# Chunked linear attention with pairs inside blocks of four as one product, and a later split of x

## The edit

The levels 2 and 1 and the diagonal product are taken out. In their place, for each place s (0 to 3) in a block of four, the queries at that place meet a copy of the keys scaled by the power of w that belongs to the distance, and by u at distance 0: ACT writes these keys into `k_mix` in four instructions per group, PE makes 32 products (`quad`), and DVE merges all of them with one predicated copy. The scaled keys of all five levels left have two buffers each. The scaled queries of level 4 move from ACT to DVE, in one instruction, and POOL no longer scales keys. The state is held as 48 columns for each pair of heads and is updated by one DVE instruction in place of two; its product with the queries is made for each head. Of x, only block 0 is split during attention; the split of blocks 1 to 5 moves into the first unit of the dense layers. Some tiles lie elsewhere. The diff, cut:

```diff
...
-LEVELS = [64, 32, 16, 8, 4, 2, 1]
+LEVELS = [64, 32, 16, 8, 4]
+QUAD = 4
 NL = len(LEVELS)
 HC = C // 2
 POOL_LEVELS = 4
 ACT_LEVELS = 3
-LATE = NL - POOL_LEVELS - 1
-K_LEVELS = NL - 2
-LATE_OPS = LEVELS[POOL_LEVELS:NL - 1]
+PREDS = NL - ACT_LEVELS
 MASKS = (NL - ACT_LEVELS) * HC // 2
 RING = 4
-START = 2 * RING
+START = 2 * NL
...
+QW = TB + QUAD
...
-        state = sb("state", [128, Q, B, C])
-        x_raw = sb("x_raw", [128, KT, TB])
+        state = sb("state", [128, Q, B, D])
+        r_late = sb("r_late", [128, B, 2, C // 2])
+        k_sc += [sb(f"k_sc{i}", [128, B, C]) for i in range(RING, 2 * NL)]
...
+        def distance(d):
+            run = k_mix[:, d * (QW - 1):QUAD * QW - d]
+            return run.rearrange("p (w m s) -> p w m s", w=QUAD - d, s=QUAD)[:, :, 0:TB // QUAD, 0]
...
+            nc.gpsimd.memset(k_mix[:, :], 0.0).then_inc(cleared, 1)
             nc.gpsimd.memset(state[:, :, :, :], 0.0).then_inc(cleared, 1)
+            for t in k_sc[NL:]:
+                nc.gpsimd.memset(t[:, :, :], 0.0).then_inc(cleared, 1)
...
-                b = LEVELS[K_LEVELS]
-                pool.wait_ge(level_done, START + NL * (4 * c + q) - NL + K_LEVELS + 1)
-                halves = [a.rearrange("p (n t i) -> p n t i", t=2, i=b)[:, :, 0, :]
-                          for a in (k_late[0:PR, :, :].rearrange("p a c -> p (a c)"), g[0:PR, K_T, :])]
-                nc.gpsimd.tensor_tensor(halves[0], halves[1],
-                                        pw_dn[0:PR, q, C - b:C].unsqueeze(1).broadcast_to([PR, TB // (2 * b), b]),
-                                        ALU.mult).then_inc(k_late_done, 1)
...
-            def late_r(c, q, i):
+            def mix_k(c, q):
                 c, q = c + q // Q, q % Q
                 act.wait_ge(rk_in[q % 2], 16 * (2 * c + q // 2 + 1))
-                act.wait_ge(level_done, START + NL * (4 * c + q - 1) + POOL_LEVELS + i + 1)
-                b = LEVELS[POOL_LEVELS + i]
-                src = by_head(q).rearrange("p a h (n t i) -> p (a h n) t i", t=2, i=b)[:, :, 1, :]
-                dst = r_late[i][:, :, :, :].rearrange("p a h (n i) -> p (a h n) i", i=b)
-                for p in range(b):
-                    nc.scalar.activation(dst[:, :, p], src[:, :, p], ACT.Copy,
-                                         scale=pw_up[:, q, p:p + 1] if p else 1.0).then_inc(r_late_done, 1)
-            def bonus_k(c, q):
-                c, q = c + q // Q, q % Q
-                act.wait_ge(rk_in[q % 2], 16 * (2 * c + q // 2 + 1))
-                act.wait_ge(diag_done, 4 * c + q)
-                nc.scalar.activation(ku[:, :, :].rearrange("p a c -> p (a c)"), rk[q % 2][:, K_T, :], ACT.Copy,
-                                     scale=wu_sb[:, 1, q:q + 1]).then_inc(ku_done, 1)
+                act.wait_ge(quad_done, 4 * c + q)
+                tokens = rk[q % 2][:, K_T, :].rearrange("p (m s) -> p s m", s=QUAD)
+                for d, scale in enumerate((wu_sb[:, 1, q:q + 1], 1.0, pw_up[:, q, 1:2], pw_up[:, q, 2:3])):
+                    nc.scalar.activation(distance(d), tokens[:, 0:QUAD - d, :], ACT.Copy,
+                                         scale=scale).then_inc(mix_done, 1)
...
-                    if first and k == FT:
-                        for tile in range(KT):
-                            split_x(NC - 1, tile)
                     act.wait_ge(h_up, t + 1)
                     act.wait_ge(h_down, t + 1)
                     nc.scalar.activation(h_hi[k % HB][:, :], ps[:, k % 2, :], ACT.Relu).then_inc(relu_hi, 1)
                     weights_between(u, k, first)
+                    if first and k // FT < NC - 1 and k % FT < KT:
+                        split_x(k // FT + 1, k % FT)
...
             def scale_k(c, q, levels):
                 c, q = c + q // Q, q % Q
                 dve.wait_ge(rk_in[q % 2], 16 * (2 * c + q // 2 + 1))
                 for lev in levels:
-                    b, n = LEVELS[lev], K_LEVELS * q + lev
+                    b = LEVELS[lev]
                     view = lambda a: a.rearrange("p (n t i) -> p n t i", t=2, i=b)[:, :, 0, :]
-                    dve.wait_ge(level_done, used(c, q, lev, K_LEVELS))
+                    dve.wait_ge(level_done, START + NL * (4 * c + q - 2) + lev + 1)
                     nc.vector.tensor_tensor(
-                        view(k_sc[n % RING][0:PR, :, :].rearrange("p a c -> p (a c)")),
+                        view(k_sc[q % 2 * NL + lev][0:PR, :, :].rearrange("p a c -> p (a c)")),
                         view(rk[q % 2][0:PR, K_T, :]),
                         pw_dn[0:PR, q, C - b:C].unsqueeze(1).broadcast_to([PR, TB // (2 * b), b]),
                         ALU.mult).then_inc(k_scaled, 1)
+            def late_r(c, q):
+                c, q = c + q // Q, q % Q
+                dve.wait_ge(rk_in[q % 2], 16 * (2 * c + q // 2 + 1))
+                dve.wait_ge(level_done, START + NL * (4 * c + q))
+                b = LEVELS[POOL_LEVELS]
+                src = by_head(q).rearrange("p a h (n t i) -> p (a h n) t i", t=2, i=b)[:, :, 1, :]
+                dst = r_late[:, :, :, :].rearrange("p a h (n i) -> p (a h n) i", i=b)
+                pw = pw_up[:, q, 0:b].unsqueeze(1).broadcast_to([128, TB // b, b])
+                nc.vector.tensor_tensor(dst, src, pw, ALU.mult).then_inc(r_late_done, 1)
...
-                dve.wait_ge(merged_act, sum(ACT_COPIES) * (4 * c + q + 1))
-                dve.wait_ge(diag_done, 4 * c + q + 1)
-                dve.sem_inc(passed_dve, 1)
-                nc.vector.copy_predicated(
-                    half[:, :, :], mask_sb[:, MASKS:].unsqueeze(1).broadcast_to([128, 2 * B, HC]),
-                    ps_d.rearrange("p (h i) -> p h i", i=HC)).then_inc(merged_diag, 1)
+                dve.wait_ge(merged_act, COPIES + COPIES * (4 * c + q + 1))
                 for lev in range(ACT_LEVELS, NL):
-                    if more and lev > ACT_LEVELS:
-                        scale_k(c, q + 1, [lev - ACT_LEVELS - 1])
                     b, n = LEVELS[lev], NL * q + lev
                     dst = half[:, :, :].rearrange("p h (n t i) -> p h n t i", t=2, i=b)[:, :, :, 1, :]
                     first = (lev - ACT_LEVELS) * HC // 2
                     scores = ps[:, n % RING, 0:2 * C].rearrange("p (h n i) -> p h n i", h=2 * B, i=b)
                     if lev > ACT_LEVELS:
-                        dve.wait_ge(merged_dve, RING + 4 * (4 * c + q) + lev - ACT_LEVELS)
-                    else:
-                        dve.wait_ge(merged_diag, 4 * c + q + 1)
-                    dve.wait_ge(level_done, START + NL * Q * c + n + 1)
+                        dve.wait_ge(merged_dve, PREDS + PREDS * (4 * c + q) + lev - ACT_LEVELS)
+                    dve.wait_ge(level_done, START + NL * (4 * c + q) + lev + 1)
                     dve.sem_inc(passed_dve, 1)
                     nc.vector.copy_predicated(
                         dst, mask.unsqueeze(1).broadcast_to([128, 2 * B, HC // (2 * b), b]),
                         scores).then_inc(merged_dve, 1)
+                    if more:
+                        scale_k(c, q + 1, [lev - ACT_LEVELS])
+                dve.wait_ge(merged_dve, PREDS + PREDS * (4 * c + q + 1))
+                dve.wait_ge(quad_done, 4 * c + q + 1)
+                dve.sem_inc(passed_dve, 1)
+                nc.vector.copy_predicated(
+                    half[:, :, :], mask_sb[:, MASKS:].unsqueeze(1).broadcast_to([128, 2 * B, HC]),
+                    ps_d.rearrange("p (h i) -> p h i", i=HC)).then_inc(merged_quad, 1)
                 if more:
-                    scale_k(c, q + 1, [NL - ACT_LEVELS - 1])
+                    scale_k(c, q + 1, range(PREDS, NL))
+                    late_r(c, q + 1)
             def new_state(c, q):
                 dve.wait_ge(st_done, 2 + 4 * c + q + 1)
-                for par in range(2):
-                    rows, cols = slice(par * HP, par * HP + D), slice(par * HP, par * HP + D)
-                    s = state[rows, q, :, cols]
-                    nc.vector.scalar_tensor_tensor(
-                        s, s, w_sq[rows, 7, q:q + 1], ps_s[rows, :].rearrange("p (a e) -> p a e", a=B)[:, :, cols],
-                        ALU.mult, ALU.add).then_inc(state_new, 1)
+                nc.vector.scalar_tensor_tensor(
+                    state[0:PR, q, :, :], state[0:PR, q, :, :], w_sq[0:PR, 7, q:q + 1],
+                    ps_s[0:PR, 0:B * D].rearrange("p (a e) -> p a e", a=B), ALU.mult, ALU.add).then_inc(state_new, 1)
...
-            def diagonal(c, q):
+            pe.wait_ge(cleared, 2 + NL)
+            pe.wait_ge(cleared_dve, NL)
+            def quad(c, q):
                 group = 4 * c + q
-                pe.wait_ge(ku_done, group + 1)
-                pe.wait_ge(merged_diag, group)
-                for a in range(B):
-                    for j in range(2):
-                        rows = slice(j * HC, (j + 1) * HC)
-                        last = nc.tensor.matmul(ps_d[rows, a * C:(a + 1) * C], ku[:, a, rows], by_head(q)[:, a, :, rows],
```

(156 more changed lines are left out.)

8 lines of the change are left out of this document (1 added, 7 removed).

## The program it belongs to

```python
# r, k, v: [4, 8, 768, 48] float32; w, u: [8, 48]
for t in range(768):                       # attention
    kv = einsum('bhd,bhe->bhde', k[:, :, t], v[:, :, t])
    y[:, :, t] = einsum('bhd,bhde->bhe', r[:, :, t], state + u * kv)
    state = w * state + kv
x = y as [3072 tokens, 384]
p = domain_probs / (sum + 1e-9)
x = sum over 4 experts of p[:, e] * (relu(x @ w1[e]) @ w2[e])   # 384 -> 1024 -> 384
h = x @ w_in                                                   # 384 -> 2048
out = (h * cos(h)) @ w_out
```

## Where the time went without the edit

| | |
|---|---|
| median of 3 executions (lowest, highest) | 1460.43 us (1458.86, 1460.71) |
| the profiled execution, its span | 1462.7 us, 1460.9 us |
| PE, PEld busy | 1408.9 us (96%), 1135.3 us (78%) |
| DVE busy | 892.7 us (61%) |
| ACT, POOL busy | 653.7 us (45%), 434.7 us (30%) |

### One profiled run, no edit

One profiled execution on the slowest core, in us unless ns is written; L12 is line 12 of the kernel. 1 busy time (PEld: TensorE's weight loads), 2 busy tenths in 40 slices (PEclk: granted clock), 3 DMA queues, 4 the chain that ended last, 5 costly groups with the idle time before them and its releaser, 6 DMA issues.

```text
span 1460.9 us, 25021 instructions
## 1 busy us (share of the span) xinstructions
PE 1408.9 (96%) x8982; PEld 1135.3 (78%) x8982; DVE 892.7 (61%) x1063; ACT 653.7 (45%) x1207; POOL 434.7 (30%) x321
## 2 busy tenths in 40 slices
PE   7788888999999999999999999999999999999998
PEld 5676666788888888888888888888878888888886
DVE  8989997334433334333343333434499989899887
ACT  6788887211111111111111111112377777777675
POOL 6778886210110110101101101101054344344332
PEclk9899999999999999999999999999999999999999
DMA  4455554101020110110111101101100001000011
GB/s 185 162 194 182 175 178 138 49 36 36 16 62 17 36 36 14 43 36 14 36 36 27 52 14 36 36 22 36 29 0 22 22 1 37 7 22 0 13 53 65
DMA packets 24119, 79.40 MB, mean 54 GB/s; under 512 B 3984, under 2 KB 4112, under 8 KB 21008
## 3 DMA queue, kind: packets, MB, share of 16 engines
q1 hardware_dynamic: 23936, 78.91, 16.1%
q10 hardware_dynamic: 144, 0.00, 0.0%
HBM read 69.41 MB, written 4.77 MB: 51 GB/s over the span
## 4 chain that ended last, share of the span: by engine, by line
PE 88%; DVE 6%; issue 4%; ACT 1%; DVEq 0%; POOL 0%; POOLq 0%; ACTq 0%
PE ps L1039 41%; PE ps L1049 40%; PE ps L994 3%; DVE k_sc L714 2%; PE ps L1012 2%; DVE a_half L753 1%; PE ps L1016 1%; DVE state L766 1%; DVE a_half L735 1%; PE ps L946 0%; PE ps L981 0%; DVE dp_sum L695 0%; DVE r_st L725 0%; PE ps L1029 0%; ACT a_half L532 0%
## 5 line engine op out<-in xcount | busy, mean ns | idle before, releaser
L1039 PE MATMUL ps<-x_hi,w_split 128*128 (+1 forms) x1728 | 589.4, 395 | 1.9 <-DVE h_lo L785 1.9
L1049 PE MATMUL ps<-h_hi,w_split 128*128 128x512 f32 x1728 | 581.7, 390 | 3.2 <-POOL h_lo L443 3.2
L785 DVE SCALAR_TENSOR_TENSOR h_lo<-ps,h_hi 128x512 fp32r<-128x512 f32 x192 | 132.8, 692 | 495.3 <-ACT h_hi L606 495.1
L606 ACT ACTIVATE h_hi<-ps 128x512 fp32r<-128x512 f32 x192 | 114.7, 598 | 643.1 <-PE ps L1039 643.1
L1049 PEld LDWEIGHTS ps<-h_hi,w_split 128*128 128x128 f32 x1728 | 324.5, 188 | 81.7 <-POOL h_lo L443 6.5
L1039 PEld LDWEIGHTS ps<-x_hi,w_split 128*128 128x128 f32 x1728 | 324.2, 188 | 80.1 <-DVE h_lo L785 2.2
L1039 PE MATMUL ps<-x_lo,w_split 128*128 (+1 forms) x864 | 341.0, 395 | 0.0
L1049 PE MATMUL ps<-h_lo,w_split 128*128 128x512 f32 x864 | 339.6, 393 | 0.0
L407 POOL TENSOR_TENSOR w_split<-w_raw,w_split 128x512 f32 (+1 forms) x72 | 101.9, 1417 | 698.4 <-ACT w_split L553 698.4
L443 POOL TENSOR_TENSOR h_lo<-h_ang,h_hi 128x512 fp32r<-128x512 f32 x96 | 126.3, 1316 | 263.7 <-ACT h_hi L628 263.7
L1039 PEld LDWEIGHTS ps<-x_lo,w_split 128*128 128x128 f32 x864 | 162.2, 188 | 37.8
(11 more groups left out here) (76 smaller groups left out, 1101.7 us busy)
## 6 DMA issues: line engine op xcount, KB each, us to landing
rk<-rk_groups SPq DMA_DIRECT2D x24, 1280.0 KB, 5.5
p_bc<-p_rows SPq DMA_DIRECT2D x48, 256.0 KB, 3.2
w_raw<-w_up SPq DMA_DIRECT2D x12, 768.0 KB, 5.1
w_raw<-w_dn SPq DMA_DIRECT2D x12, 768.0 KB, 5.5
vv<-v_groups SPq DMA_DIRECT2D x24, 256.0 KB, 3.6
out<-acc SPq DMA_DIRECT2D x5, 768.0 KB, 3.8
x_raw<-y_sb SPq DMA_DIRECT2D x36, 96.0 KB, 2.4
x_raw<-y_sb SPq DMA_DIRECT2D x12, 64.0 KB, 2.0
```

The lines of the kernel that those rows point to most:

```text
L606: nc.scalar.activation(h_hi[k % HB][:, :], ps[:, k % 2, :], ACT.Relu).then_inc(relu_hi, 1)
L785: nc.vector.scalar_tensor_tensor(h_lo[k % HB][:, :], ps[:, k % 2, :], 0.0, h_hi[k % HB][:, :].bitcast(F32), ALU.max, ALU.subtract).then_in ...
L1039: last = nc.tensor.matmul(ps[:, k % 2, :], up(parity, w, i, k % FT), x[:, i, ds(col, TB)], start=i == 0 and n == 0, stop=i == KT - 1 and n ...
L1049: last = nc.tensor.matmul(ps_acc[half][:, m, :], down(parity, w, ft, m), h[k % HB][:, :], start=ft == 0 and n == 0, stop=ft == FT - 1 and ...
```

## Timing with the edit

Change in run time: -2.7%.

The kernel after took 1421.0 us (median of 4 executions, 1419.7 to 1422.0) against 1460.6 us of the kernel before beside it: a ratio of 0.973, 95% interval 0.971 to 0.974. In the profiled execution the span is 1417.9 us and was 1460.9 us.

What follows compares the result with a forecast made beforehand. DVE was taken to set the attention's pace, with DVE-POOL exclusion and PE limiting the gain: a group from about 9.5 to 8.7 us, 24 x 0.8, about 19 us less. Forecast 1441 us, 1429 to 1453 in 8 cases of 10.

Steps and rivals of the forecast that it cites:

- the move of tiles: Placing some tiles at other addresses; the prediction gave no time for it and counted a gain only in the attention.
- The attention, forecast at 24 x 0.8 = 19 us: Each of 24 attention groups was to fall from about 9.5 to 8.7 us, about 19 us in all.
- What DVE sheds, about 2.4 us a group: Attention: two predicated copies (2 x 0.73 us), one state update (about 0.42) and usually a split of x (0.68) leave DVE.
- the new query scaling: Attention, on DVE: one added scaling of queries per group, priced at 0.7 to 1.6 us.
- That DVE's scalings and POOL's instructions hold each other up: Attention: key scalings and POOL's instructions exclude each other, six of the former sharing a group with five of POOL's.
- its serial 8.5 us: Attention: time per group of the key scalings and POOL's instructions, which cannot overlap, put near 8.5 us.
- That 64 loads for the short products take 2 us: Attention, on PE: the new product's 64 loads should take 2 us, about what the removed products took, so no gain.
- That the fifteen splits of x hide in the first dense unit: Dense layers: the fifteen splits moved into the first unit should hide behind PE.

## Looking back

### Why the prediction missed: half of the gain was in the layout

The main cause of the measured 39.6 us is in two parts of about equal size. In the dense layers, which fill 83% of the time, nine up products fell from 2.10 to 2.04 us and nine down products from 2.06 to 2.04, 288 times each, because tiles were moved: with that layout alone the kernel before fell from 1458.5 to 1443.0 us, and from the first dense product to the end it takes 1193.3 us, as the kernel after does (1193.2), in place of 1213.7. For the up products the cause is the distance between the addresses of x and the weights, which now start at the same address modulo 512 bytes (as far as the runs separate it: the hidden tiles moved with the weights in each). In the attention the first dense product came 22.5 us earlier; the largest part of this that was tried alone is the key scaling taken off POOL, which took the kernel before with the new layout from 1443.0 to 1427.3 us.

- *The step that failed: the move of tiles was given no price.* The sum held only the attention. The term left out measured 13 to 19 us by the medians and 20.5 us in the profiled executions, and 1441 less 20 is the 1421 us that was measured. The profile of before held a sign: nine up products took 2.10 us and nine down products 2.06 us, on one clock and with the same number of columns; the addresses of their operands are among the few things that differ.
- *The attention, forecast at 24 x 0.8 = 19 us: near in size, in part by luck.* The start of the dense layers moved by 22.5 us. A group after was put at 8.7 us and measured 8.72 over the whole attention and 8.53 in a quiet stretch. But before it was 9.91, where the prediction had taken 9.5, so a group fell by 1.19 us and the 23 steps from the first group to the last by 27.5 us. Of this 5 us were lost at the ends, which the prediction did not count: the first query scaling for the state comes 1 us later, and the dense layers begin 8.8 us after the last one, where it was 4.8 us.
- *What DVE sheds, about 2.4 us a group, less 0.7 to 1.6 for the new query scaling: the terms were right, but not as a reason.* The new scaling took 0.68 us. But DVE's busy time holds its waits for POOL: without the two predicated copies (1.46 us a group) the kernel before with the new layout fell by only 6.7 us, 0.28 us a group. Its key scalings grew from 1.05 to 1.14 us on the mean, and DVE's idle time from 3.6 to 8.2 of 100 us. In the kernel after a key scaling takes 1.18 us.
- *That DVE's scalings and POOL's instructions hold each other up: right, and worth more than forecast.* The prediction priced the 0.8 us taken off POOL only inside its serial 8.5 us. Alone it was worth 15.7 us. The Trainium skill says this in its page "SBUF — State Buffer", section "Who interferes with whom": a DVE instruction with two inputs in SBUF contends with a GpSimd instruction that reads SBUF, and the second to issue blocks. The traces agree: a key scaling took 0.45 us with POOL idle, and 1.18 us was the median of the 52 between 100 and 200 us in the kernel before; the predicated copies, which take one of their inputs from PSUM, stayed at 0.42 to 0.45 us for the levels 8 and 4 and at 0.73 to 0.75 us for 2 and 1. With POOL's scaling put back into the kernel after, a query scaling waited longer than that rule of the Trainium skill says: 8.5 us, through seven POOL instructions that started after it. POOL is stretched too: its four query scalings of a group took 6.56 us in the kernel before and 4.99 us while DVE stood in that wait. So the runs do not tell apart whether the lock or the length of POOL's own list sets the pace.
- *That 64 loads for the short products take 2 us: right.* They took 2.05 us.
- *That the fifteen splits of x hide in the first dense unit: right.* (Twelve of them were moved there; three stood there before.) From the first dense product to the end it takes 1193.2 us with all fifteen there, and 1193.3 us in the kernel before with the new layout, where only the three of block 5 are there. With the twelve put back into the attention the kernel took 1424.2 us, too near to 1421.0 to tell.

In the attention the key scaling taken off POOL and the copies taken off DVE gave 15.7 and 6.7 us, each alone, and the full change about 22 us. That this is their sum shows little: the full change also adds a query scaling on DVE, and what the one state update in place of two, the second buffer of the scaled keys and the smaller state are worth was not tried by itself.

### What to carry to other kernels

Give an allocation that shifts tiles a price of its own: where a product repeats thousands of times, compare the time per product between stages with the same shape, and if they differ at the same clock, look at the distance between the addresses of its two operands. Where DVE is busy nearly always, take one of its instructions and compare its shortest with its usual duration; if they differ, the busy time is partly waiting, and shortening DVE's list may mostly lengthen its waits, while shortening the other engine's list pays, as it did here.

### What the runs showed of the hardware

- A run of nine products of 128 x 512 took 2.04 us with moving and stationary operands at the same address modulo 512 bytes (both at 160 or both at 192 modulo 256) and 2.10 us with the stationary operand 32 bytes further on, whichever of the two was moved, or 64 further on as in the kernel before: 3%, at a granted clock of 1.00. Other distances, and the moving operand further on, were not tried. Why the down products of the kernel before took 2.06 us, with both operands at 192, stays open: with x at 160 and them at 192 they took 2.04 us.
- A DVE instruction of 128 x 512 with two inputs in SBUF waited 8.5 us, through seven POOL instructions in a row, in 7 of 24 groups of the run with POOL's scaling put back; in the other groups it took 0.67 to 1.87 us. It is not a matter of its shape: a key scaling of 112 x 256 in the same run waited 6.70 us, from 16.71 us on, through five POOL instructions that started after it, where between 81 and 217 us none took more than 1.51 us. What decides between a wait for one POOL instruction and a wait for all that follow was not tried.
